# Batch 0 of a fused attention, channel-mix and Fourier kernel: another order of loads, vector work and gates

**Profiler page.** How to read it: one execution, slowest core, us unless ns; L and a number is a source line. 1 busy time by engine, 2 the same in 40 slices (tenths; PEclk the granted TensorE clock), 3 DMA queues, 4 the chain that set the end, 5 groups by cost and what they waited for, 6 DMA issues and landing times.

```text
span 1631.1 us, 25853 instructions
## 1 busy us (share of the span) xinstructions
PE 1572.0 (96%) x9744; PEld 1415.4 (87%) x9744; DVE 702.8 (43%) x1347; ACT 522.6 (32%) x984; POOL 357.3 (22%) x219
## 2 busy tenths in 40 slices
PE   3799999999999999999999999999999999999998
PEld 2689999999999999999988888888888888888887
DVE  5656464646464644588844223131222222231311
ACT  3546464545455554344432111111111111111110
POOL 2343332425151527577422000000000000000000
PEclk9999999999999999999999999999999999999999
DMA  8532323141404012466650202001020202020100
GB/s 160 145 88 59 88 59 94 51 112 32 116 32 112 29 33 91 162 204 219 205 191 27 78 1 77 0 30 47 0 77 0 77 0 77 0 77 0 52 1 26
DMA packets 163901, 119.48 MB, mean 73 GB/s; under 512 B 119109, under 2 KB 136710, under 8 KB 161798
## 3 DMA queue, kind: packets, MB, share of 16 engines
q1 hardware_dynamic: 156742, 116.97, 24.5%
q10 hardware_dynamic: 7104, 1.77, 0.7%
HBM read 80.96 MB, written 37.75 MB: 73 GB/s over the span
## 4 chain that ended last, share of the span: by engine, by line
PE 85%; DVE 4%; DMA 3%; POOL 2%; issue 2%; ACT 2%; SPq 1%; DVEq 0%; ACTq 0%; POOLq 0%
PE bank L336 26%; PE bank L338 26%; PE bank L337 26%; PE bank L685 2%; DMA x2T<-x_scratch 2%; PE bank L712 1%; PE bank L827 1%; POOL xk_lo L1574 1%; POOL xr_lo L1569 1%; PE bank L698 1%; PE bank L817 1%; DVE qmax L1215 1%; DVE kmix L1163 1%; DMA qn<-in_q 1%; DVE kmix L1161 1%
## 5 line engine op out<-in xcount | busy, mean ns | idle before, releaser
L1525 DVE SCALAR_TENSOR_TENSOR h_lo<-bank,h_hi 128x512 fp32r<-128x512 f32 x144 | 99.5, 691 | 565.0 <-ACT h_hi L1140 565.0
L1140 ACT ACTIVATE h_hi<-bank 128x512 fp32r<-128x512 f32 x144 | 86.2, 598 | 657.9 <-PE bank L338 657.9
L336 PE MATMUL bank<-unT_hi,w_hi 128*128 128x512 f32 x576 | 224.2, 389 | 1.7 <-DVE unT_lo L1475 1.7
L338 PE MATMUL bank<-unT_hi,w_lo 128*128 128x512 f32 x576 | 224.1, 389 | 0.0
L337 PE MATMUL bank<-unT_lo,w_hi 128*128 128x512 f32 x576 | 224.1, 389 | 0.0
L336 PE MATMUL bank<-xk_hi,wk_hi 128*128 128x288 f32 x512 | 159.5, 312 | 9.4 <-DVE sq_lo L1341 9.3
L336 PE MATMUL bank<-sq_hi,wv_hi 128*128 128x288 f32 x512 | 160.9, 314 | 4.9 <-DVE sq_lo L1341 4.9
L337 PE MATMUL bank<-xk_lo,wk_hi 128*128 128x288 f32 x512 | 153.0, 299 | 0.0
L338 PE MATMUL bank<-xk_hi,wk_lo 128*128 128x288 f32 x512 | 153.0, 299 | 0.0
L338 PE MATMUL bank<-sq_hi,wv_lo 128*128 128x288 f32 x512 | 151.3, 295 | 0.0
L337 PE MATMUL bank<-sq_lo,wv_hi 128*128 128x288 f32 x512 | 151.2, 295 | 0.0
(11 more groups left out here) (190 smaller groups left out, 3560.9 us busy)
## 6 DMA issues: line engine op xcount, KB each, us to landing
x_scratch<-x2o SPq DMA_DIRECT2D x64, 144.0 KB, 2.0
x2f_scratch<-x2f SPq DMA_DIRECT2D x32, 288.0 KB, 2.6
x2fT<-x2f_scratch SPq DMA_DIRECT2D x8, 1152.0 KB, 6.7
x2T<-x_scratch SPq DMA_DIRECT2D x8, 1152.0 KB, 7.1
u_scratch<-ub SPq DMA_DIRECT2D x48, 192.0 KB, 2.7
un<-u_scratch SPq DMA_DIRECT2D x9, 1024.0 KB, 7.8
ures<-u_scratch SPq DMA_DIRECT2D x9, 1024.0 KB, 5.9
out<-ob SPq DMA_DIRECT2D x36, 256.0 KB, 2.1
```

Source lines behind the costliest of these rows:

```text
L336: nc.tensor.matmul(out_, l_hi, r_hi, start=first, stop=False)
L338: return nc.tensor.matmul(out_, l_lo, r_hi, start=False, stop=last)
L1140: act.activation(h_hi[:, f % RING], bank[4 + f % 2][:], ACT.Relu).then_inc(h_hi_done, 1)
L1525: dve.scalar_tensor_tensor(out=h_lo[:, f % RING], in0=bank[4 + f % 2][:], scalar=0.0, in1=h_hi[:, f % RING].bitcast(F32), op0=ALU.max, op1 ...
```

**Starting point.**

| what | value |
|---|---|
| median time, 3 runs | 1635.68 us |
| the profiled execution's own time | 1632.88 us |
| its span in the profile | 1631.1 us |
| TensorE busy | 1572.0 us (96%) |
| VectorE, ScalarE, GpSimd busy | 43%, 32%, 22% |
| mean granted clock of TensorE | 0.995 |

**Reference program.**

```python
# attention without a score matrix
q_s = exp(q - max(q, -1));  q_s /= sum(q_s, -1) + 1e-9      # softmax over features
k_s = exp(k - max(k, 2));   k_s /= sum(k_s, 2) + 1e-9       # softmax over tokens
kv  = einsum('bhsd,bhse->bhde', k_s, v)
x   = einsum('bhsd,bhde->bhse', q_s, kv)                    # to (B, S, 512)
# channel mix; x_prev is x one token earlier
xk = mu_k * x + (1 - mu_k) * x_prev;  xr = mu_r * x + (1 - mu_r) * x_prev
x2 = sigmoid(xr @ w_r) * (maximum(xk @ w_k, 0) ** 2 @ w_v)  # w_k (512, 1024), w_v (1024, 512)
# Fourier mix, layer norm and MLP
u   = x2 + real(fft(fft(x2, axis=1), axis=2))
out = u + maximum(layernorm(u) @ w_ch1, 0) @ w_ch2          # 512 -> 2048 -> 512
```

**Change tried.** All loads of batch 0 but the two scale vectors go to SyncE's queue, in the order k, q's first half, v, q's second half, weights; before, ScalarE's queue carried k's second half and v. The next batch's v is loaded ahead of the next q. VectorE subtracts k's maximum before it reduces q's second half. The gates 2 and 3 of the first half go to banks 4 and 5, and q's last transposes go behind `up(0)` and `up(1)`. The chain of the next batch's k, the attention of batch 0's second half and the mixing move one or two tiles back, and the splitting of the weights is divided anew among ScalarE, GpSimd and VectorE. The products themselves are unchanged. The diff, cut to its core:

```diff
@@ -321,6 +321,9 @@
 
     def misc(u):
         return bank[6 + u[0]]
+
+    def first_gate(c):
+        return misc(gate_use(0, 0, c)) if c < 2 else bank[2 + c]
 
     def wait_free(e, u):
         after(e, misc_free[u[0]], u[1])
...
@@ -484,27 +487,27 @@
                 sp.dma_start(x2f_dram[b, :, p::2, at], x2f[:, p]).then_inc(x2f_stored[p], DMA)
 
         sp.dma_start(ident[:], ident_in).then_inc(const_in, DMA)
-        for h in range(H // 2):
-            sp.dma_start(kn[:, :, h], k[0, h].rearrange("(p t) d -> p t d", p=TOK)).then_inc(k_first_in, DMA)
-        for t in range(NT):
-            sp.dma_start(qn[:, t], q[0, :, t * TOK:(t + 1) * TOK, :].rearrange("h p d -> p h d")).then_inc(
-                q_first_in if t < NT // 2 else q_in, DMA)
-        for n in range(R_READY):
-            chunk_load(sp, n)
-        with nc.allow_non_contiguous_dma(reason="512 scale factors, once"):
-            sp.dma_start(mus[:, 0], mu_k.rearrange("(c p) -> p c", p=P)).then_inc(mu_in, DMA)
-            sp.dma_start(mus[:, 1], mu_r.rearrange("(c p) -> p c", p=P)).then_inc(mu_in, DMA)
-        for n in range(R_READY, SLOTS):
+        for h in range(H):
+            sp.dma_start(kn[:, :, h], k[0, h].rearrange("(p t) d -> p t d", p=TOK)).then_inc(k_first_in if h < H // 2 else k_in, DMA)
+
+        def load_first_q(ts, done):
+            for t in ts:
+                sp.dma_start(qn[:, t], q[0, :, t * TOK:(t + 1) * TOK, :].rearrange("h p d -> p h d")).then_inc(done, DMA)
+
+        load_first_q(range(JT), q_first_in)
+        load_v(0)
+        load_first_q(range(JT, NT), q_in)
+        for n in range(SLOTS):
             chunk_load(sp, n)
         sp.wait_ge(kv_first, 2)
         load_k(1)
         for n in range(SLOTS, K_READY + 2):
             chunk_load(sp, n)
+        load_v(1)
+        for n in range(K_READY + 2, K_READY + 4):
+            chunk_load(sp, n)
         wait_full(sp, first_use("qT", 5))
         load_q(1)
-        for n in range(K_READY + 2, K_READY + 4):
-            chunk_load(sp, n)
-        load_v(1)
         for n in range(K_READY + 4, V_READY):
             chunk_load(sp, n)
 
...
@@ -720,21 +723,26 @@
                 pe.wait_ge(xr_lo_done, m + 1)
             for c in range(NC):
                 u = gate_use(b, h, c)
-                wait_free(pe, u)
+                if not begin or c < 2:
+                    wait_free(pe, u)
+                to = first_gate(c) if begin else misc(u)
                 of = slice(ORDER[c] * P, (ORDER[c] + 1) * P)
                 for kc in range(NC):
                     if begin and c == 0:
                         pe.wait_ge(*((xr_lo_first, kc + 1) if kc < NC - 1 else (xr_lo_done, 1)))
-                    mm = split3(misc(u)[:, 0:HALF], wr_hi[:, kc, of], wr_lo[:, kc, of],
+                    mm = split3(to[:, 0:HALF], wr_hi[:, kc, of], wr_lo[:, kc, of],
                                 xr_hi[:, h, kc], xr_lo[:, h, kc], kc == 0, kc == NC - 1)
-                mm.then_inc(misc_full[u[0]], 1)
-            if begin:
-                q_turn(0, range(NT // 2, NT))
+                if begin and c >= 2:
+                    mm.then_inc(gate_first, 1)
+                else:
+                    mm.then_inc(misc_full[u[0]], 1)
             pe.wait_ge(xk_hi_done, m + 1)
             pe.wait_ge(xk_lo_done, m + 1)
 
             def up(f):
                 after(pe, sq_lo_done, NF * m + (f - 1))
+                if begin and f < 2:
+                    pe.wait_ge(gate_read, f + 1)
                 if begin and f in (0, NF // 2):
                     chunks_ready(pe, R_READY + (K_READY - R_READY) // (2 if f == 0 else 1))
                 for kc in range(NC):
...
@@ -757,18 +765,24 @@
                 mm.then_inc(sq_used, 1)
 
             up(0)
-            if beside and h == 0:
+            if begin:
+                q_turn(0, range(3, 5))
+            elif beside and h == 0:
                 k_max_turn(b + 1)
             up(1)
+            if begin:
+                q_turn(0, range(5, 6))
             for f in range(NF):
                 if f + 2 < NF:
                     up(f + 2)
                 if beside and h == 0:
-                    if f == 0:
+                    if begin and f == 2:
+                        k_max_turn(1)
+                    if f == (3 if begin else 0):
                         k_max_spread(b + 1)
-                    if begin and f in (3, 4):
-                        attend(0, 1, range(2 * f - 6, 2 * f - 5))
-                    if f == (5 if begin else 4):
+                    if begin and f in (4, 5):
+                        attend(0, 1, range(2 * f - 8, 2 * f - 7))
+                    if f == (7 if begin else 4):
                         kv(b + 1)
                 if beside and h == 1:
                     if f in (1, 2):
...
@@ -776,8 +790,8 @@
                     if 3 <= f < 7:
                         attend(b + 1, (f - 3) // 2, range((f - 3) % 2 * 2, (f - 3) % 2 * 2 + 1))
                 down(f)
-                if begin and f in (3, 4):
-                    attend(0, 1, range(2 * f - 5, 2 * f - 4))
+                if begin and f in (4, 5):
+                    attend(0, 1, range(2 * f - 7, 2 * f - 6))
                 if beside and h == 1:
                     if f in (1, 2):
                         q_turn(b + 1, range(3 * f - 1, 3 * f))
...
@@ -974,15 +988,19 @@
 
         def half(b, h, beside):
             m = 2 * b + h
+            begin = isinstance(b, int) and b == 0 and h == 0
             for c in range(NC):
                 u = gate_use(b, h, c)
-                wait_full(act, u)
-                after(act, x2_made, 4 * m + (c - 3))
-                act.activation(gate[:, c], misc(u)[:, 0:HALF], ACT.Sigmoid).then_inc(misc_free[u[0]], 1)
-                if isinstance(b, int) and b == 0 and h == 0:
-                    chunk_hi(R_READY + 5 + c)
-            if isinstance(b, int) and b == 0 and h == 0:
-                q_turned(nc.scalar, 0, range(NT // 2, NT))
+                if begin and c >= 2:
+                    act.wait_ge(gate_first, c - 1)
+                    act.activation(gate[:, c], first_gate(c)[:, 0:HALF], ACT.Sigmoid).then_inc(gate_read, 1)
+                else:
+                    wait_full(act, u)
+                    after(act, x2_made, 4 * m + (c - 3))
+                    act.activation(gate[:, c], misc(u)[:, 0:HALF], ACT.Sigmoid).then_inc(misc_free[u[0]], 1)
+            if begin:
+                for n in range(R_READY + 4, R_READY + 6):
+                    chunk_hi(n)
 
             def hi(f):
                 after(act, sq_used, NF * m + (f - 3))
...
@@ -996,15 +1014,20 @@
                 act.activation(relu1[:], bank[4 + f % 2][:, 0:HALF], ACT.Relu).then_inc(relu_ready, 1)
                 hi(f)
                 if h == 0:
-                    if isinstance(b, int) and b == 0 and f in (3, 4):
-                        scale_prev(0, 1, range(2 * f - 6, 2 * f - 4))
-                    if f == (5 if isinstance(b, int) and b == 0 else 4 if beside else 2):
+                    if begin and f < 2:
+                        q_turned(nc.scalar, 0, (range(3, 5), range(5, 6))[f])
+                    if begin and f == 0:
+                        for n in range(R_READY + 6, K_READY + 1):
+                            chunk_hi(n)
+                    if begin and f in (5, 6):
+                        scale_prev(0, 1, range(2 * f - 10, 2 * f - 8))
+                    if f == (7 if begin else 4 if beside else 2):
                         mixed_hi_r(b, 1)
-                    if f == (6 if beside else 3):
+                    if f == (7 if begin else 6 if beside else 3):
                         mixed_hi_k(b, 1)
                     if beside:
-                        if f in (2, 3):
-                            k_exp(b + 1, f - 2)
+                        if f in ((4, 5) if begin else (2, 3)):
+                            k_exp(b + 1, f - (4 if begin else 2))
                         if f in (6 if isinstance(b, int) else 1, 7):
                             q_exp(b + 1, f // 7)
                         if f == 7:
...
@@ -1054,23 +1077,21 @@
             act.wait_ge(qT_first, 1)
             act.copy(qT[:, :, 1:1 + TOK], bank[0][:, 0:NC * TOK].rearrange("p (c n) -> p c n", c=NC)).then_inc(qT_first_read, 1)
 
-        for h in range(H // 2, H):
-            act.dma_start(kn[:, :, h], k[0, h].rearrange("(p t) d -> p t d", p=TOK)).then_inc(k_in, DMA)
-        for h in range(H):
-            act.dma_start(vn[:, :, h // 2, (h % 2) * E:(h % 2 + 1) * E],
-                          v[0, h].rearrange("(p t) d -> p t d", p=TOK)).then_inc(v_in, DMA)
+        with nc.allow_non_contiguous_dma(reason="512 scale factors, once"):
+            act.dma_start(mus[:, 0], mu_k.rearrange("(c p) -> p c", p=P)).then_inc(mu_in, DMA)
+            act.dma_start(mus[:, 1], mu_r.rearrange("(c p) -> p c", p=P)).then_inc(mu_in, DMA)
         k_exp(0, 0)
         k_exp(0, 1)
         q_exp(0, 0)
+        for n in range(2):
+            chunk_hi(n)
```

(86 more changed lines are left out.)

**Predicted.** The prediction took TensorE, busy 96% of the 1631.1 us span, as the bound, with only batch 0's losses winnable. Start (5 to 7 us) and gates (6.2 us), less 2 us, became 1635.7 - 11, about 1625 us, range 1617 to 1634.

**Outcome.** The edit saved 0.91% of the run time.

The changed kernel takes 1620.92 us (median of 5 runs, 1619.09 to 1621.45) against 1634.57 us (1632.32 to 1640.82) of the kernel before, measured beside it: a ratio of 0.9909, 95% interval 0.989 to 0.9927, or 13.65 us less. The forecast was 1625 us, range 1617 to 1634.

A forecast was written before the change was run, and what follows sets the result against it.

The forecast's parts named there:

- The sum: Whole kernel: start and gates together win 11 to 13 us, 2 us taken off for the tiles, giving about 1625 us.
- 5 to 7 us at the start: Start of batch 0: most of TensorE's 7.8 us wait for k's exponentials comes back, about 5 to 7 us.
- 6.2 us at the gates: Batch 0's gates: four banks and the casts' new places remove TensorE's waits of 2.9 and 3.3 us, 6.2 us.
- Only batch 0 can be won, and what it wins is kept: Whole span: only TensorE's losses in batch 0 can be won back; everything later moves forward by as much.
- 2 us lost inside the tiles: Tiles: earlier wanted weights and the next k's chain may lengthen 8.6 us of waits for squares' low parts; 2 us off.
- The next k's chain two tiles later: Last tiles: the next k's chain meets them, one reason the 8.6 us of waits may grow; within the 2 us off.
- Faster by over 0.5%, chance 0.70: Whole kernel: chance 0.70 of faster by over 0.5%, 0.24 of within 0.5%, 0.06 of slower by over 0.5%.
- The way to a slower kernel: Single queue delays v and w_v, the 8.6 us double, start gains under 5: about 1639 us; slower by over 0.5%: 0.06.

**Why the prediction was right, and where it was not.**

The kernel became 13.65 us faster, 0.9909 of the time before, and the forecast was 1625 us in a range of 1617 to 1634 us; 1620.92 us was measured. The main cause is that batch 0 ends earlier, in two parts of nearly equal size. The work ahead of the tiles (loads, k's subtraction, gates, placing of the weights' casts) is worth 6.5 us alone: with the changed kernel's tiles put back to their old order it took 1628.00 us, against 1634.47 us of the kernel before. The later attention and mixing inside the tiles, with the later chain of the next k, is worth 5.8 us alone: put into the kernel before by itself it gave 1629.03 us, against 1634.86 us. Within the second part the gain comes from attention and mixing, with what moves beside them (the next k and v's product, the next q's maxima, casts), and the later k chain costs: with k's chain early again and the rest as changed, the kernel took 1616.43 us.

**The sum: right in part by luck.** The prediction added 5 to 7 us at the start and 6.2 us at the gates, took off 2 us for the tiles and came to 9 to 11 us. In the profiled executions TensorE stands still for 10.6 us less until the next half's gates, but made up otherwise: 6.0 us at the start (where the matmuls took 0.6 us longer), 2.0 us from the first gate to the first `down`, and 2.6 us won, not lost, behind it. Two wrong terms made up for each other. Another 3.0 us came from a term that the prediction didn't have: the same number of matmuls took 60.1 instead of 63.1 us, at a mean granted clock of 0.96 instead of 0.92 (right behind a wait of 4.45 us in the kernel before, for one, it was 0.51 for 3.0 us). That is about what the gain has over the forecast. These are single executions, good to about a microsecond.

**Only batch 0 can be won, and what it wins is kept.** Right in the main. TensorE was busy 96% of the span and the next half's gates began 13.6 us earlier in the profiled execution. But its span was only 11.5 us shorter, as TensorE stood still for 20.0 instead of 18.0 us behind them; whether that is the change or scatter isn't shown.

**5 to 7 us at the start, by k's subtraction ahead of the maximum of q's second half and one queue.** The size was right: the first gate came at 35.74 instead of 41.17 us, 5.4 us earlier. The way to it was half right. The product of k and v began 7.1 us earlier. Of these, 3.2 us are the wait that the prediction had in mind (4.6 us for v in place of 7.8 us for k's exponential). The other 3.9 us are k's maximum, spread by TensorE at 13.64 instead of 17.55 us, which the prediction's sum didn't count: VectorE no longer reduces q ahead of it, and with the two old queues it still came at 14.27 us. Then 1.7 us were lost again, with a wait of 2.2 us for q's normalization, a limit that the prediction had named. The swap of the subtraction by itself, in the kernel before, moved the first gate by 2.9 us and the time by 2.9 us. With the two old queues in the changed kernel the first gate of the profiled execution came only 0.57 us later, while the median was 3.3 us higher with a spread of 8 us; how much the single queue gives stays open between nothing and 5 us.

**6.2 us at the gates, by four banks and the casts' new places.** This term was too large. The two waits that it counted, 2.9 us for a gate's read and 3.3 us ahead of q's transposes, did go, but waits of 2.4 us for q's normalization and 1.7 us for the low part of w_k came in their place. From the first gate to the first `down` it is 18.27 instead of 23.45 us, 5.2 us less, of which only 2.0 us are less waiting; the rest is a granted clock of 1.00 instead of 0.85 and a few transposes of the next k that moved behind the first `down`. The four banks gave nothing: with all four gates in the two shared banks again the kernel took 1619.38 us, and TensorE waited 2.4 us for a gate's read and then no longer for w_k's low part and q's normalization, which come late whatever the gates do. What removed the 3.3 us is seen in the rows of the kernel before (start us, us, engine, line, what, idle before):

```profile
54.77 0.62 ACT L446 CAST wk_hi<-stage_more 128x512 fp32r<-128x512 f32 x1 [3.83 <-DMA stage_more<-in_moe_w_k]
55.30 0.40 ACT L981 ACTIVATE gate<-bank 128x288 f32<-128x288 f32 x1
55.75 1.79 PE L698 MATMUL bank<-ident,qn 96*128 96x96 f32 x8 [3.33 <-ACT gate L981]
```

The cast had waited 3.83 us for its w_k chunk, the last gate's sigmoid follows it, and q's transposes, which stood ahead of the first `up`, waited for that sigmoid. In the changed kernel no cast stands between the sigmoids of the gates (the next two come right behind the last one, at 43.75 and 44.26 us), and the transposes stand behind the first `up` tiles:

```profile
49.35 0.85 PE L701 MATMUL bank<-ident,qn 96*128 96x96 f32 x8 [2.38 <-POOL qn L1591]
```

Which of these two moves does how much was not tried apart.

**2 us lost inside the tiles, as the waits for the squares' low parts might grow from 8.6 us.** This step failed, in sign: the waits fell to 6.0 us. I counted the next k's chain as work that meets later tiles, and did not look at who waits for whom inside a tile. In the old order ScalarE scales the attention of the second half in the tile in which TensorE computes it, partly behind that tile's `down`; ScalarE stands still for it (5.52 us with the changed kernel's tiles put back to the old order), all its later instructions stand behind, the next tile's ReLU among them, and TensorE waits 4.45 and then 2.90 us for the square that follows. The kernel before has the same two waits; no kernel with the later order has them. One tile later the next tile's ReLU and square come first and TensorE has work while ScalarE waits. The Trainium skill says the same of the order ("PSUM — Partial Sum Buffer", section "Engine vs sequencer instructions": the queues of ScalarE, VectorE and GpSimd are strictly first in, first out); the trace agrees, with the ReLU at 72.98 us behind the scaling of attention that began at 68.23 us in the kernel with the old tiles.

**The next k's chain two tiles later.** The prediction saw that it meets the last tiles, and there it was right: the later chain helps the first tile and costs more behind it. With k's three maxima ahead of the tiles and all else as changed the first `down` starts 13.75 us after the first `up` (43.72 to 57.47 us), against 8.89 us with them behind; but from there to the next gates it is 29.08 us without a gap, against 36.60 us, and the time is 1616.43 against 1620.92 us. In the changed kernel VectorE waits 2.4 us for k's spread maximum, subtracts it from 66.54 us on, reduces q and splits a weight chunk, and only at 70.97 us makes the low part of a square for which TensorE waits 3.4 us.

**Faster by over 0.5%, chance 0.70.** It was 0.91%. The way to a slower kernel that the prediction named, v and w_v late in a single queue, showed only as the 4.6 us for v, which is less than the 7.8 us that it replaced.

**What to carry to other kernels.**

In an engine that takes its work in order, an instruction that needs another engine's product of the same step belongs one step later, behind the next step's own work: ScalarE's wait of 5.52 us cost TensorE 4.45 us in one order, and one tile later, with k's chain early, its wait of 2.74 us cost nothing. When work moves from one stretch to the next, compare the two together: the stretch from the first gate to the first `up` shrank by 6.7 us, but q's last transposes had left it, and up to the first `down` only 5.2 us remain. A wait that an extra buffer removes is worth only what the next waits behind it leave: here two extra banks took away a wait of 2.4 us and no time. When a change moves several things, take them out one at a time, since one of them may cost: here the kernel takes 1616.43 instead of 1620.92 us without the later k chain.

**What the runs showed of the hardware.**

A VectorE instruction can stretch while GpSimd is busy. In the changed kernel with its tiles put back to the old order one subtraction for w_v, 0.69 us elsewhere in the same trace, took 7.35 us while GpSimd worked without a pause (rows in order of time):

```profile
83.29 2.76 POOL L1579 TENSOR_TENSOR qn<-qn,qmax 96x1536 f32<-96x1536 f32 x1
...
84.43 7.35 DVE L459 TENSOR_TENSOR wv_lo<-stage_more,wv_hi 128x512 fp32r<-128x512 f32 x1 [1.04 <-ACT wv_hi L449]
...
86.01 2.63 POOL L1596 TENSOR_TENSOR xr_lo<-rmix,xr_hi 128x1152 fp32r<-128x1152 f32 x1
88.61 2.62 POOL L1601 TENSOR_TENSOR xk_lo<-kmix,xk_hi 128x1152 fp32r<-128x1152 f32 x1
91.20 1.73 POOL L459 TENSOR_TENSOR wv_lo<-stage_more,wv_hi 128x512 fp32r<-128x512 f32 x1
```

It ended at 91.78 us, 0.55 us after a run of three of GpSimd's instructions. The Trainium skill ("SBUF — State Buffer", section "Who interferes with whom") states that a VectorE instruction with two inputs in SBUF contends with a GpSimd instruction that reads it, under an exclusive lock; the trace agrees, and shows that the wait can last through several of GpSimd's instructions.

After a long wait TensorE's granted clock can fall to its lower level, so that the wait costs more than itself. In the kernel before the clock was 0.51 (1.2 of 2.4 GHz) from 82.11 to 85.12 us, right behind the wait of 4.45 us, and the 128x288 matmuls there took 0.44 us each; behind the wait of 2.90 us, at 90.99 us, they took 0.29 us at first and 0.44 us from 91.93 us on. Over longer stretches the clock went with the gaps in most of these kernels, not in all. From the first `down` to the next gates it was 0.91 in the kernel before and with the old tiles put back, whose waits for squares were 7.7 and 7.3 us from 40 us on, 0.95 in the changed kernel (5.1 us), and 0.97 with k's chain early, where there was no gap. But in the kernel before with k's subtraction first it was 0.96, with TensorE standing still for 41.31 - 31.05 = 10.3 us of the stretch.
